# Attention in halves of 64 positions from the second tile on, with a product of h between the two parts of the products with the state

**Trace summary.** The page is one execution under the profiler, slowest core; times in us unless marked ns, Lnnn a source line. Parts: engine busy times, 40 slices in busy tenths (PEclk is TensorE's granted clock), DMA queues, the critical chain, the costliest instruction groups (busy, mean ns, idle before and its releaser), DMA issues.

```text
span 870.7 us, 13191 instructions
## 1 busy us (share of the span) xinstructions
PE 864.5 (99%) x5083; PEld 715.6 (82%) x5083; DVE 348.8 (40%) x523; ACT 368.8 (42%) x681; POOL 236.5 (27%) x213
## 2 busy tenths in 40 slices
PE   9999999999999999999999999999999999999998
PEld 8998888888888888777888888888888888888886
DVE  7756235324433451433243433333433333334233
ACT  4543232232223222222465754445644446544444
POOL 5969304222241342131175411002220003100000
PEclk9999999999999999999999999999999999999999
DMA  9464212312320422221223100000100000100001
GB/s 275 149 196 126 71 53 76 79 50 64 90 75 28 114 78 65 55 73 25 85 74 109 36 1 1 0 1 1 73 1 0 2 1 0 73 1 1 1 0 73
DMA packets 38128, 49.56 MB, mean 57 GB/s; under 512 B 5905, under 2 KB 30354, under 8 KB 38066
## 3 DMA queue, kind: packets, MB, share of 16 engines
q1 hardware_dynamic: 37536, 48.52, 19.0%
q10 hardware_dynamic: 530, 0.20, 0.1%
HBM read 36.11 MB, written 4.72 MB: 47 GB/s over the span
## 4 chain that ended last, share of the span: by engine, by line
PE 99%; DVE 0%; issue 0%; POOL 0%; ACT 0%; POOLq 0%; DVEq 0%; ACTq 0%
PE h L1333 24%; PE acc L1361 22%; PE h L1405 21%; PE acc L1508 11%; PE pair L1508 8%; PE a_bank L1508 4%; PE a_bank L1217 3%; PE pair L1250 2%; PE pair L1263 1%; PE a_bank L1275 1%; PE pair L1236 0%; PE pair L1243 0%; PE acc L1200 0%; PE pair L1200 0%; PE h L1217 0%
## 5 line engine op out<-in xcount | busy, mean ns | idle before, releaser
L1333 PE MATMUL h<-xs,win_hi 128*128 128x512 f32 (+1 forms) x636 | 178.3, 378 | 0.2 <-DVE g_lo L1080 0.2
L1080 DVE TENSOR_TENSOR g_lo<-h,g_hi 128x512 fp32r<-128x512 f32 (+1 forms) x106 | 67.8, 640 | 235.0 <-ACT g_hi L763 235.0
L1333 PEld LDWEIGHTS h<-xs,win_hi 128*128 128x128 f32 x636 | 111.7, 188 | 22.6 <-issue 1.1
L1151 DVE TENSOR_TENSOR g_lo<-arena,g_hi 128x512 fp32r<-128x512 f32 (+1 forms) x97 | 67.1, 692 | 133.2 <-ACT g_hi L890 133.2
L759 ACT ACTIVATE h<-h 128x512 f32<-128x512 f32 (+1 forms) x106 | 57.5, 543 | 137.0 <-PE h L1333 133.8
L763 ACT ACTIVATE g_hi<-h 128x512 fp32r<-128x512 f32 (+1 forms) x106 | 59.2, 558 | 125.7 <-PE acc L1361 125.1
L1143 DVE TENSOR_TENSOR arena<-h,arena 128x512 f32<-128x512 f32 (+1 forms) x97 | 66.5, 686 | 102.5 <-ACT arena L903 85.7
L559 POOL TENSOR_TENSOR arena<-arena 112x1024 f32<-112x1024 f32 x20 | 47.7, 2385 | 195.0 <-DMA arena<-in_rk 189.2
L887 ACT ACTIVATE arena<-arena 128x512 f32<-128x512 f32 (+1 forms) x97 | 60.9, 628 | 93.7 <-DVE arena L1143 93.7
L903 ACT ACTIVATE arena<-h 128x512 f32<-128x512 f32 x96 | 56.7, 590 | 80.6 <-PE h L1405 80.2
L1361 PE MATMUL acc<-g_hi,wout_hi 128*128 128x512 f32 (+1 forms) x318 | 84.9, 369 | 0.0
(11 more groups left out here) (163 smaller groups left out, 1383.2 us busy)
## 6 DMA issues: line engine op xcount, KB each, us to landing
mid<-in_wts SPq DMA_DIRECT2D x24, 384.0 KB, 6.1
arena<-in_rk SPq DMA_DIRECT2D x46, 192.0 KB, 3.4
xs<-xt SPq DMA_DIRECT2D x117, 48.0 KB, 2.0
arena<-in_k SPq DMA_DIRECT2D x22, 192.0 KB, 3.7
arena<-in_r SPq DMA_DIRECT2D x22, 192.0 KB, 4.0
arena<-in_v SPq DMA_DIRECT2D x22, 192.0 KB, 3.9
arena<-in_wts SPq DMA_DIRECT2D x8, 384.0 KB, 3.3
out<-mid SPq DMA_DIRECT2D x4, 768.0 KB, 3.2
```

What stands on the lines that cost most here:

```text
L1080: dve.tensor_tensor(g_lo[:, g % 2, cols], h_cols(g), f32(g_hi[:, g % 2, cols]), ALU.subtract).then_inc(glo_done, 1)
L1151: dve.tensor_tensor(g_lo[:, g % 2, cols], h_of(n)[:, cols], f32(g_hi[:, g % 2, cols]), ALU.subtract).then_inc(glo_done, 1)
L1333: ins = pe.matmul(hb, w[:, f, kd, :], x_part(lo, par, kd)[:, c0:c1], start=i + kd == 0, stop=i == 2 and kd == KD - 1)
```

**Timings so far.**

| what | value |
|---|---|
| time, median of 3 runs | 871.98 us (871.65 to 872.35) |
| the profiled execution's span | 870.7 us |
| PE (TensorE) busy | 864.5 us, 99% of the span |
| PEld (weight loads) | 715.6 us, 82% |
| DVE (VectorE) busy | 348.8 us, 40% |
| ACT (ScalarE) busy | 368.8 us, 42% |
| POOL (GpSimd) busy | 236.5 us, 27% |
| granted TensorE clock | at least 9 tenths in all 40 slices |
| chain that ended last | PE 99% |
| of it the attention's products from L1217 to L1275 | a_bank L1217 3%, pair L1250 2%, pair L1263 1%, a_bank L1275 1% |

**Reference program.**

```python
# r, k, v: (B=4, H=8, S=768, D=48); w, u: (H, D)
for t in range(S):
    kt, vt, rt = k[:, :, t], v[:, :, t], r[:, :, t]
    cur = einsum('bhd,bhe->bhde', u[None] * kt, vt)
    y[:, :, t] = einsum('bhd,bhde->bhe', rt, state + cur)
    state = w[None, :, :, None] * state + einsum('bhd,bhe->bhde', kt, vt)
x = y as (3072, 384)
h = x @ w_in                      # (384, 2048)
x = (h / (1 + exp(-1.702 * h))) @ w_out
h = x @ w_in2
out = (h * tanh(softplus(h))) @ w_out2
```

**Change tried.** From the second tile on a chunk is done in two halves of 64 positions. The scores are 16 products of 64x64 in place of 8 of 128x128; the update of the state is made per half, right after the scores, in 16 products of 64 rows; the state is aged and added to twice, with the state half way kept beside it; the products of the masked scores with v are 16 of 64 rows and 64 columns; the products with the state are 16 of 64 columns, in two parts of 8, the first after the first matmul of an `up`, the second, with the products inside the chunk behind it, after the second matmul. The last tile's chunks get an update too, since the state half way needs it. The decay tables are those for 64 positions.

```diff
-        def y_part(n, hp, a):
+        def y_part(hp, half, sub):
             p0 = hp % 2 * ODD
-            c0 = a * 512 + hp // 2 * CH
-            return pair[p0:p0 + D, c0:c0 + CH]
+            c0 = sub * 512 + (half * 2 + hp // 2) * SUB
+            return pair[p0:p0 + D, c0:c0 + SUB]
...
# GpSimd: decayed k now before the second step of the bonus
             def rest(n):
-                bonus(n)
-                if n < (NT - 1) * B:
-                    decay_k(n)
+                bonus_rk(n)
+                decay_k(n)
+                bonus_rku(n)
...
# VectorE, from the second tile on
+            def later_attention(n):
+                age(n)
+                select_sub(n, 0)
+                select_sub(n, 1)
+                step(n)
+                if n < (NT - 1) * B:
+                    age_again(n)
+                diagonal(n)
+                if n < (NT - 1) * B:
+                    step_again(n)
...
# TensorE, scores
+                if n >= B:
+                    for hp in range(HP):
+                        for sub in range(2):
+                            for half, p0 in enumerate((0, ODD)):
+                                own = slice(sub * SUB, (sub + 1) * SUB)
+                                pe.matmul(banks[half][sub * SUB:(sub + 1) * SUB, hp * SUB:(hp + 1) * SUB], e.rk[p0:p0 + D, 1, hp, own],
+                                          e.rk[p0:p0 + D, 0, hp, own], start=True, stop=True)
+                    return
...
# TensorE, inside
-                                ins = pe.matmul(y_part(n, hp, half), e.vs[:, 2 * hp + half, :], e.amat[:, half, hp, :],
-                                                start=n < B and i == 0, stop=i == 1, skip_group_check=True)
+                                for sub, s0 in enumerate((0, SUB)):
+                                    ins = pe.matmul(y_part(hp, half, sub), e.vs[s0:s0 + SUB, 2 * hp + half, :], amat_sub[s0:s0 + SUB, half, hp, :],
+                                                    start=False, stop=i == 1 and half == 1, skip_group_check=True)
...
-            def before(n):
-                b = n % B
-                pe.wait_ge(state_new, max(n - B + 1, B))
+            def before(n, turned):
+                e = buffers(n)
+                if n < (NT - 1) * B:
+                    pe.wait_ge(state_new, n + 1)
+                pe.wait_ge(stepped, n - B + 1)
                 pe.wait_ge(sel_done, n * 2 + 2)
                 pe.wait_ge(xlo_done, n)
...
+                if not turned:
+                    pe.wait_ge(turned_done, n - B + 1)
+                for hp in range(HP):
+                    for half, p0 in enumerate((0, ODD)):
+                        sub = half ^ turned
+                        of = half_way if sub else state_at(n)
+                        ins = pe.matmul(y_part(hp, half, sub), of[p0:p0 + D, hp, :], e.rk[p0:p0 + D, 0, hp, sub * SUB:(sub + 1) * SUB],
+                                        start=turned == 1 and hp < 2, stop=False, skip_group_check=True)
+                if turned:
+                    ins.then_inc(turned_done, 1)
+
+            def update_halves(n):
+                e = buffers(n)
+                a, b = divmod(n, B)
+                pe.wait_ge(ks_dec, n - B + 1)
+                pe.wait_ge(v_in[b], a * 16 + 16)
+                for hp in range(HP):
+                    for half, p0 in enumerate((0, ODD)):
+                        for sub, s0 in enumerate((0, SUB)):
+                            ins = pe.matmul(sub_update(sub)[p0:p0 + D, hp, :], e.ks[s0:s0 + SUB, 2 * hp + half, :],
+                                            e.vs[s0:s0 + SUB, 2 * hp + half, :], start=True, stop=True)
+                ins.then_inc(ds_done, 1)
...
                 if s in SCORES[t] and SCORES[t][s] > EARLY:
                     scores(SCORES[t][s])
+                    if SCORES[t][s] >= B:
+                        update_halves(SCORES[t][s])
                 if s in BURST[t]:
                     if BURST[t][s] >= B:
-                        before(BURST[t][s])
+                        before(BURST[t][s], 1)
+                        return
...
+            def attention_end(t, s):
+                if s in BURST[t] and BURST[t][s] >= B:
+                    before(BURST[t][s], 0)
+                    inside(BURST[t][s])
...
# up: beside() after the first matmul, beside_next() after the second
                         if i + kd == 0:
                             beside()
+                        if (i, kd) == (0, 1):
+                            beside_next()
```

More of the change, by code:

```diff
@@ L35 @@
 ODD = 64
+SUB = CH // 2
 PR_ROWS = ODD + D
@@ L132, in operands, with state_at @@
             return Buffers(rk=rk[b % 2], ks=ks[b % 2], vs=vs[b % 2], rr=rr[b % 2], amat=amat)
+        def state_at(n):
+            place = (n - B) % (B + 1)
+            return fifth_state if place == B else state[:, place]
         SLOTS = 10
@@ L154, in first_operands @@
             return e
-        vs_pad = [part(DM).rearrange("p (g i e) -> p g i e", g=2, i=KD) for _ in range(2)]
+        pads = [part(DM) for _ in range(2)]
+        vs_pad = [pad.rearrange("p (g i e) -> p g i e", g=2, i=KD) for pad in pads]
+        decay_sub = pads[0]
+        mask_sub = part(SUB)
+        ident_sub = part(SUB)
+        amat_sub = amat[:, 0].rearrange("p h t -> p (h t)").rearrange("p (a h t) -> p a h t", a=2, h=HP)
+        beside_amat = amat[0:PR_ROWS, 1].rearrange("p h t -> p (h t)")
+        half_way = beside_amat[:, 0:HP * D].rearrange("p (h e) -> p h e", h=HP)
+        fifth_state = beside_amat[:, HP * D:2 * HP * D].rearrange("p (h e) -> p h e", h=HP)
         later = [operands(b) for b in range(B)]
@@ L231, in mlp_rwkv_program @@
         ds_done = sem("ds_done")
+        sub_table = sem("sub_table")
+        sub_masks = sem("sub_masks")
         aged = sem("aged")
+        stepped = sem("stepped")
+        turned_done = sem("turned_done")
+        aged_again = sem("aged_again")
+        w_96 = sem("w_96")
         state_new = sem("state_new")
@@ L313, in x_block @@
                 return xs[:, lo, 0:KD, b * CH:(b + 1) * CH]
-            return xt[0:PR_ROWS, n % 2, lo].rearrange("p (a i) t -> p a i t", a=2)
+            return xt[0:PR_ROWS, n % 2, lo].rearrange("p h (c t) -> p c h t", c=2)
         def y_block(n):
@@ L319, in y_block @@
                 return y_of(n)[:, 0:KD * CH].rearrange("p (k t) -> p k t", k=KD)
-            return pair[0:PR_ROWS, :].rearrange("p (a c) -> p a c", a=2)[:, :, 0:2 * CH].rearrange("p a (i t) -> p a i t", i=2)
+            return pair[0:PR_ROWS, :].rearrange("p (c x) -> p c x", c=2)[:, :, 0:HP * SUB].rearrange("p c (h t) -> p c h t", h=HP)
         def moves(n):
@@ L349, in own_update, with sub_update @@
             return update_of(n)[0:PR_ROWS, :].rearrange("p (h e) -> p h e", h=HP)
+        def sub_update(sub):
+            return (a_bank, b_bank)[sub][0:PR_ROWS, HP * SUB:HP * (SUB + D)].rearrange("p (h e) -> p h e", h=HP)
         def mid_cols(tile, kd, n=1):
@@ L431, in load_rest @@
             def load_rest(n):
-                sp.wait_ge(ds_done, n - B + 1 if n < B + EARLY else min(n - 1, (NT - 1) * B))
+                sp.wait_ge(ds_done, n - B + 1 if n < B + EARLY else n - 1)
                 load_k(n)
@@ L490, in _ @@
                 sp.wait_ge(y_done, n - 1)
+                if n == B:
+                    sp.wait_ge(dtab, 2)
+                    for p0 in (0, SUB):
+                        sp.dma_start(decay_sub[p0:p0 + SUB, :], decay_s[SUB:CH, :]).then_inc(sub_table, 16)
                 load_rk(n)
@@ L536, in _, with bonus_rk @@
                 pool.memset(vs_pad[n], 0.0).then_inc(padded, 1)
-            def bonus(n):
+            def bonus_rk(n):
                 e = buffers(n)
@@ L545, in bonus, with bonus_rku @@
                 pool.tensor_tensor(heads, heads, e.ks, ALU.mult).then_inc(rr_step, 1)
+            def bonus_rku(n):
+                e = buffers(n)
                 pool.wait_ge(rr_step, (n - EARLY) * 2 + 1)
                 pool.tensor_tensor(e.rr, e.rr, bonus_u, ALU.mult).then_inc(rr_step, 1)
+            def bonus(n):
+                bonus_rk(n)
+                bonus_rku(n)
             def decay_k(n):
                 e = buffers(n)
-                pool.tensor_tensor(e.ks, e.ks, decay_s.rearrange("p (h d) -> p h d", h=H), ALU.mult).then_inc(ks_dec, 1)
+                if n == B:
+                    pool.wait_ge(sub_table, 32)
+                pool.wait_ge(rr_step, (n - EARLY) * 2 + 1)
+                pool.tensor_tensor(e.ks, e.ks, decay_sub.rearrange("p (h d) -> p h d", h=H), ALU.mult).then_inc(ks_dec, 1)
             def prepare(n):
                 a, b = divmod(n, B)
-                e = buffers(n)
+                rows = buffers(n).rk.rearrange("p a h (c t) -> p (a h) c t", c=2)
+                twice = decay.rearrange("p a (h o) t -> p (a h) o t", o=1)[:, :, :, SUB // 2:SUB // 2 + SUB]
                 pool.wait_ge(rk_in[b], a * 32 + 32)
```

(86 more changed lines are left out.)

**Effect.** The kernel now needs 0.85% less time.

The changed kernel takes 864.62 us, median of 4 runs (863.35 to 865.96), against 871.84 us for the kernel before, median of 4 (871.65 to 872.35): a ratio of 0.9915, 95% interval 0.9901 to 0.9929. It is 7.2 us faster.

The account below looks back on a forecast made before the run. TensorE, busy 99% of the span, was taken to bound the kernel. 0.5 us more a block made 10 us over 20 blocks, and the last four chunks' update 2 us: about 12 us slower, 884 us, range 863 to 899.

Parts of the forecast that it names:

- I take 25 to 28 ns as what a short record costs, however few its columns: In TensorE's attention products: each short record costs 25 to 28 ns, as the 48-column records came 28 ns apart.
- The sum of 128 records: In one chunk's attention block on TensorE: 128 short records take 3.2 to 3.6 us, against 3.04 us before.
- The rival named: TensorE's attention block: 64 columns cost a quarter of 55 ns; about 0.8 us less, near 858 us; faster by over 0.2%: 0.27.
- A third switch and the wait for the first state part: In each attention block on TensorE: another switch between kinds of product, plus that wait, add some 0.15 us.
- The added update of the last four chunks: In the last four chunks, which had no update: 32 records, about 0.45 us more each, 2 us.
- VectorE's shorter selects and two-step state stay off the path: On VectorE: the shorter selects and the state done in two steps stay off the path.

**Why the time fell, and where the prediction failed.**

**What decided it.** A chunk, the attention of one batch's 128 positions, is now done in halves of 64, so each small product fits one quarter of TensorE's array, and the loops take the four quarters in turn, so four products run at once. A float32 product leaves two records in the trace; one chunk's 64 records took 3.04 us, its 128 records now take 2.17 us, 17 ns each. With the same products in an order in which only two at once find free quarters the kernel took 878.9 us, slower than the 871.9 us of before; in the order of the change it takes 864.6 us. So without four quarters in turn there is no gain: with them it is 0.64 us a chunk, what the switches between kinds of product cost taken off, and 8.75 us behind the first tile.

**What the quarters need beside the order.** The gain is in the products that got less work: the scores (1.09 to 0.51 us) and their products with v (0.92 to 0.56 us), for which the part between the two halves of the positions is no longer made. The update of the state, on quarters too but with as much work as before, went from 0.45 to 0.47 us. This follows from the code and these times; no run keeps the whole work on four quarters.

**The step that failed: "I take 25 to 28 ns as what a short record costs, however few its columns".** The forecast was 884 us (863 to 899), slower; it came to 864.6 us, inside the range but on the other side of the 871.8 us of before. The shortest records of the kernel before, of 48 columns in the state's update, took 28 ns each (0.45 us for 16), and this was taken as a limit of issue. It was not one. They have 128 rows and share two halves of the array, in pairs. Their group is 0.53 us long in the trace and a record of them 0.21 us (median 208 ns), so the eight pairs start within 0.32 us, 45 ns a pair and 23 ns a record; the other 0.13 us is the switch to the next kind. And 45 ns is near what the columns ask for: pairs of 128 columns came 0.11 us apart, so 48 columns are some 41 ns, an estimate.

The trace of the kernel before spoke against such a limit in two more places: the two records of a pair started 0.01 us apart (224.53 and 224.54 us), and the products with the state, which already fell on four quarters in turn, took 36 ns for a record of 128 columns, where the products of the scores with v, on two halves, took 57 ns. Records of 64 columns over four quarters came about 16 ns apart (32 scores in 0.51 us), those of 48 columns 15 ns with the switch behind them. The sum of 128 records was set at 3.2 to 3.6 us and measured 2.17 us.

The Trainium skill states the same floor in TensorE: Matmul & The Clock Gate, part 1: start to start never under about 25 ns, however short the product. This trace differs, for products on different quarters: pairs start less than 10 ns apart. The measurement decides. The Trainium skill in TensorEngine Tiling (Array Packing), Key Properties, says that different tiles of the array can load and multiply in parallel, and with that the trace agrees.

**The rival named was the right mechanism, its size nearly right.** "Records in four quarters overlap freely" was the forecast's other way, with 0.44 us for the scores, 0.45 for the update, 0.46 for the scores' products with v and 0.58 for those with the state, a saving of 0.8 us a chunk and 858 us. Its own terms make 1.93 us, which is 1.1 us less than 3.04, or 0.96 with the 0.15 us for the third switch; 0.8 does not follow from them. Measured: 0.51, 0.47, 0.56 and 0.63 us, and 0.64 us a chunk.

**The switches: small, and about as put.** A third switch and the wait for the first state part were set at 0.15 us a chunk; the product of h between takes 0.21 us more there than it does in a run of its like. With that product left out no difference showed (865.2 us against 864.6 us): it hides a wait of 0.18 us and costs as much in switches.

**The added update of the last four chunks: about as put.** The fifth tile, in which they lie, gained 1.07 us, where others gained 2.56 us: 0.37 us a chunk, set at 0.45.

**What the forecast left out: the first tile.** "VectorE's shorter selects and two-step state stay off the path" holds from the second tile on. In the first it did not: with the copies off VectorE, TensorE still waited 1.1 us for g_lo behind VectorE's list for a chunk, of which the four operations of the two-step state took 2.94 us. And nothing was said of the four copies of the mask and the identity that set the halves up. They took 5.3 us on VectorE, each ending 0.08 us after an operation of GpSimd; TensorE waited 2.0 us for g_lo, VectorE's result that it multiplies next, and then ran some 3 us at a granted clock of 0.5 (1.2 GHz). These four copies alone, put into the kernel before, made it 4.1 us slower (876.0 against 871.9 us); with them on ScalarE the changed kernel took 862.7 us, 1.9 us less, since that other wait came in its place. By the 4.1 us they cost about a third of what the halves gain: 8.75 us behind the first tile, and by the same 2.56 us for the four chunks in the first some 11.3 us in all, an estimate.

**What to carry to other kernels.**

Splitting small float32 products paid here where the split let work be left out, the pieces fell on different quarters of the array and the loop took the quarters in turn; the state's update, split with nothing left out, gained nothing. Count the records, but do not take the distance of records that share rows or columns for a limit of issue, and put the index that changes the quarter innermost. Look through a change for its set-up work too: a few tiny VectorE operations with two SBUF inputs, set beside a busy GpSimd, lasted as long as GpSimd's operations here, stopped TensorE for 2.0 us and in some runs brought its clock down. A product put between two dependent groups to hide a wait has to be worth more than the two switches that it makes.

**What was not expected of the hardware.**

- Four small products on four quarters start within 0.02 us, and the next four 0.06 us later: about 15 ns a record, against about 26 to 30 ns where two at once find room (32 in 0.83 us, a pair each 0.06 us).
- The order of the records is not quite that of the program: with two quarters at a time a record of the update, which follows the scores in the program, started at 212.63 us, and the last of the scores at 212.81 us.
- A 64x64 VectorE product took 1.02 to 2.33 us beside GpSimd; the same four copies on ScalarE took 0.81 us in all.
- After a pause of 2.0 us the granted clock fell to 0.5 for some 3 us in two of the traces and stayed at 1.00 in two others; runs of one kernel with a mean clock of 0.998 and of 1.000 were about 2 us apart in time.
